# GpSimd's combinations of x and the first blocks' low parts in instructions half and a third as long

**Profile.** How to read it: one execution, slowest core, us unless ns; L and a number is a source line. 1 busy time by engine, 2 the same in 40 slices (tenths; PEclk the granted TensorE clock), 3 DMA queues, 4 the chain that set the end, 5 groups by cost and what they waited for, 6 DMA issues and landing times.

```text
span 919.6 us, 14651 instructions
## 1 busy us (share of the span) xinstructions
PE 892.9 (97%) x5884; PEld 840.8 (91%) x5884; DVE 683.4 (74%) x874; ACT 502.9 (55%) x769; POOL 364.0 (40%) x301
## 2 busy tenths in 40 slices
PE   8999888999999999999999999999999999999998
PEld 7888777999999999999999998999999999999996
DVE  4666655466766666656664798997999999989987
ACT  4454554344444444444553577877666667666662
POOL 2117123388887778887885223210111011100000
PEclk9998989999999999999999999999999999999999
DMA  9963310022222222223212020002000200000102
GB/s 214 177 162 82 81 24 24 24 82 70 72 70 72 71 70 71 70 69 112 72 46 78 15 92 1 1 1 92 1 1 1 77 15 1 1 1 24 46 35 103
DMA packets 103236, 53.38 MB, mean 58 GB/s; under 512 B 58880, under 2 KB 94720, under 8 KB 103168
## 3 DMA queue, kind: packets, MB, share of 16 engines
q1 hardware_dynamic: 103168, 52.45, 21.2%
HBM read 47.71 MB, written 4.72 MB: 57 GB/s over the span
## 4 chain that ended last, share of the span: by engine, by line
PE 86%; DVE 7%; ACT 3%; SPq 2%; issue 1%; DMA 1%; DVEq 0%; ACTq 0%
PE ps L628 35%; PE ps L679 23%; PE ps L821 19%; PE ps L530 2%; PE ps L755 2%; DVE tmp L1176 1%; SPq L313 1%; PE ps L557 1%; DVE tmp L1350 1%; DVE g_lo L1192 1%; PE ps L621 1%; PE ps L616 1%; DVE tmp L1356 1%; PE ps L617 1%; PE ps L580 1%
## 5 line engine op out<-in xcount | busy, mean ns | idle before, releaser
L628 PE MATMUL ps<-x_hi,w 128*128 128x384 f32 x864 | 232.5, 339 | 0.5 <-DVE tmp L1369 0.3
L821 PE MATMUL ps<-w,g_hi 128*128 128x512 f32 x576 | 177.6, 391 | 0.0
L628 PEld LDWEIGHTS ps<-x_hi,w 128*128 128x128 f32 x864 | 158.8, 190 | 2.9 <-DVE tmp L1369 0.7
L628 PE MATMUL ps<-x_lo,w 128*128 128x384 f32 x432 | 145.7, 337 | 0.0
L454 POOL TENSOR_TENSOR w<-w 128x512 fp32r<-128x512 f32 x32 | 47.2, 1479 | 231.9 <-ACT w L939 231.9
L679 PE MATMUL ps<-x_hi,w 128*128 128x384 f32 x480 | 133.9, 334 | 1.4 <-DVE tmp L1232 1.4
L821 PEld LDWEIGHTS ps<-w,g_hi 128*128 128x128 f32 x576 | 107.4, 188 | 21.0 <-ACT g_hi L1132 0.4
L628 PE MATMUL ps<-g_hi,w 128*128 128x384 f32 x480 | 126.5, 334 | 0.0
L821 PE MATMUL ps<-w,g_lo 128*128 128x512 f32 x288 | 112.1, 392 | 0.0
L1222 DVE TENSOR_TENSOR y<-y,ps 128x384 f32<-128x384 f32 x120 | 65.7, 552 | 59.7 <-PE ps L628 59.7
L679 PE MATMUL ps<-w 128*128 128x384 f32 x540 | 103.4, 334 | 1.2 <-ACT ps L1013 1.2
(11 more groups left out here) (122 smaller groups left out, 1689.8 us busy)
## 6 DMA issues: line engine op xcount, KB each, us to landing
w<-in_moe_w_out SPq DMA_DIRECT2D x32, 256.0 KB, 2.8
out<-y SPq DMA_DIRECT2D x18, 256.0 KB, 2.0
y<-in_q SPq DMA_DIRECT2D x16, 256.0 KB, 4.2
y<-in_k SPq DMA_DIRECT2D x16, 256.0 KB, 4.7
y<-in_v SPq DMA_DIRECT2D x16, 256.0 KB, 3.3
w<-in_moe_w_a SPq DMA_DIRECT2D x16, 256.0 KB, 3.0
w<-in_moe_w_b SPq DMA_DIRECT2D x16, 256.0 KB, 3.4
w<-in_moe_w_in SPq DMA_DIRECT2D x16, 256.0 KB, 3.8
```

The costliest lines, as they stand in the source:

```text
L628: last = nc.tensor.matmul(dst, left, right, start=n == 0, stop=n == 3 * len(pairs) - 1)
L821: last = nc.tensor.matmul(out_bank(n), left[:, 2 * (m % 2) + e, u * P:(u + 1) * P], w[:, slot2(fp), right, DC * HALF + e * D:DC * HALF + ( ...
```

**Timings so far.**

| what | value |
|---|---|
| median of three runs | 919.94 us (919.65 to 920.44) |
| profiled execution | 922.66 us, its span 919.6 us |
| TensorE busy | 892.9 us (97%) |
| VectorE busy | 683.4 us (74%) |
| ScalarE busy | 502.9 us (55%) |
| GpSimd busy | 364.0 us (40%), 301 instructions |

**Reference program.**

```python
x = attention(q, k, v)          # 4 batches, 8 heads, 576 positions, in chunks of 64
x = (x @ w_a) * (x @ w_b) @ w_out          # 2304 tokens, 512 -> 1536 -> 512
h = x @ w_in                               # 512 -> 2048
g = (a0 + a1*h + a2*h*h + a3*h*h*h) / (1 + |b0|*|h| + |b1|*h*h + 1e-6)
out = g @ w_out2                           # 2048 -> 512
```

**Modification.** GpSimd makes the same values from the same operands in the same order, in shorter instructions. Each of the eight instructions of make_t1, make_t2 and make_t4 and each of the four of rest_t is cut in two of 384 columns (`by_half`), of which the second carries the semaphore's increment. rest_ws for the first two blocks (n = 0 and 1) is made in pieces of 256 columns (`HALF`): two, two and three in place of the three instructions; from n = 2 on it is as before. `sums`, `rest_wo`, `rest_w2` and everything on the other engines stay.

```diff
                 for i, (at, to) in enumerate(W_CUTS):
                     pool.wait_ge(ws_hi_done, 3 * n + i + 1)
-                    nc.gpsimd.tensor_tensor(w[:, w_slot(n), LO, at:to], raw_w(n, at, to), w[:, w_slot(n), HI, at:to],
-                                            ALU.subtract).then_inc(ws_ready, 1)
+                    pieces = [(at, to)] if n >= 2 else [(c, c + HALF) for c in range(at, to, HALF)]
+                    for start, stop in pieces:
+                        last = nc.gpsimd.tensor_tensor(w[:, w_slot(n), LO, start:stop], raw_w(n, start, stop),
+                                                       w[:, w_slot(n), HI, start:stop], ALU.subtract)
+                    last.then_inc(ws_ready, 1)
...
+            def by_half(to, one, two, op):
+                nc.gpsimd.tensor_tensor(to[:, 0, :], one[:, 0, :], two[:, 0, :], op)
+                return nc.gpsimd.tensor_tensor(to[:, 1, :], one[:, 1, :], two[:, 1, :], op)
+
             def make_t1(pair):
                 made, raw, (t1, t2, t4) = T_MAKES * pair, x_raw(pair), t_raw(pair)
                 pool.wait_ge(ab_done, 2 * G1)
-                nc.gpsimd.tensor_tensor(raw, x_block(x_hi, pair, 0, 1), x_block(x_lo, pair, 0, 1), ALU.add).then_inc(t_made, 1)
+                by_half(raw, x_block(x_hi, pair, 0, 1), x_block(x_lo, pair, 0, 1), ALU.add).then_inc(t_made, 1)
...
             def rest_t(pair, i):
                 raw, hi, lo = t_parts(pair, i)
                 pool.wait_ge(t_hi_done, T_OPS * pair + T_ORDER.index(i) + 1)
-                nc.gpsimd.tensor_tensor(lo, raw, hi, ALU.subtract).then_inc(t_ready, 1)
+                by_half(lo, raw, hi, ALU.subtract).then_inc(t_ready, 1)
```

More of the change, by code:

```diff
@@ L459, in make_t1 @@
                 pool.wait_ge(ab_done, 2 * G1)
-                nc.gpsimd.tensor_tensor(raw, x_block(x_hi, pair, 0, 1), x_block(x_lo, pair, 0, 1), ALU.add).then_inc(t_made, 1)
+                by_half(raw, x_block(x_hi, pair, 0, 1), x_block(x_lo, pair, 0, 1), ALU.add).then_inc(t_made, 1)
                 pool.wait_ge(t_made, made + 1)
-                nc.gpsimd.tensor_tensor(t1, raw, x_block(x_hi, pair, 0, 0), ALU.subtract).then_inc(t_made, 1)
+                by_half(t1, raw, x_block(x_hi, pair, 0, 0), ALU.subtract).then_inc(t_made, 1)
                 pool.wait_ge(t_made, made + 2)
-                nc.gpsimd.tensor_tensor(t1, t1, x_block(x_lo, pair, 0, 0), ALU.subtract).then_inc(t_made, 1)
+                by_half(t1, t1, x_block(x_lo, pair, 0, 0), ALU.subtract).then_inc(t_made, 1)
             def make_t2(pair):
                 made, raw, (t1, t2, t4) = T_MAKES * pair, x_raw(pair), t_raw(pair)
-                nc.gpsimd.tensor_tensor(t4, x_block(x_hi, pair, 1, 1), x_block(x_lo, pair, 1, 1), ALU.add).then_inc(t_made, 1)
+                by_half(t4, x_block(x_hi, pair, 1, 1), x_block(x_lo, pair, 1, 1), ALU.add).then_inc(t_made, 1)
                 pool.wait_ge(t_made, made + 4)
-                nc.gpsimd.tensor_tensor(t2, t4, t1, ALU.subtract).then_inc(t_made, 1)
-                nc.gpsimd.tensor_tensor(raw, t4, raw, ALU.subtract).then_inc(t_made, 1)
+                by_half(t2, t4, t1, ALU.subtract).then_inc(t_made, 1)
+                by_half(raw, t4, raw, ALU.subtract).then_inc(t_made, 1)
             def make_t4(pair):
@@ L475, in make_t4 @@
                 pool.wait_ge(t_made, made + 6)
-                nc.gpsimd.tensor_tensor(t4, x_block(x_hi, pair, 1, 0), t2, ALU.subtract).then_inc(t_made, 1)
+                by_half(t4, x_block(x_hi, pair, 1, 0), t2, ALU.subtract).then_inc(t_made, 1)
                 pool.wait_ge(t_made, made + 7)
-                nc.gpsimd.tensor_tensor(t4, t4, x_block(x_lo, pair, 1, 0), ALU.add).then_inc(t_made, 1)
+                by_half(t4, t4, x_block(x_lo, pair, 1, 0), ALU.add).then_inc(t_made, 1)
             def rest_t(pair, i):
```

**Estimate beforehand.** Between 60 and 155 us TensorE waits for VectorE, which takes turns with GpSimd by whole instructions, and then loses clock. Stall savings less 0.7 us given back make 12.8 us: 919.94 - 12.8 = 907.1 us, range 904.4 to 911.2 (70 in 100).

**Outcome.** Run time went down by 1.4%.

The changed kernel takes 906.65 us (median of four runs, 906.51 to 909.21) against 919.82 us for the kernel before (four runs): ratio 0.9862, 95% interval 0.9844 to 0.988, so 13.2 us or 1.4% faster. The prediction was 907.1 us.

> The changed kernel itself once more, on the same chip as the kernel above, to compare the two and to see how much the kernel before spreads there: ratio to before about 0.986, 906.6 us.

What follows compares the result with a forecast made beforehand.

Steps and rivals of the forecast that it cites:

- stall A: TensorE's wait at 67.0 to 70.79 us: saves 5.4 or 1.5 us by outcome; the middle, 3.4 us, was taken.
- The hold of a piece: Time from a GpSimd instruction's start until the waiting VectorE instruction really begins: 1.71 us for 768 columns, 0.86 for 384.
- stall C: TensorE's wait at 110.6 to 113.39 us: shrinks from 2.78 to 1.09 us, saving 1.69 us plus 1.67 of clock.
- the good outcome: At stall A, VectorE's L1170 gets through before GpSimd's second piece: stall 1.2 us, 2.56 + 2.87 = 5.4 us saved.
- D: TensorE's wait around 121 to 124 us: shrinks from 3.1 to 1.4 us, saving 1.69 us plus 1.67 of clock.
- F: TensorE's wait at 141.6 to 144.1 us: shrinks from 2.5 to 0.8 us, saving 1.70 us plus 1.67 of clock.
- G: TensorE's wait at 151.0 to 152.5 us: two pieces block two VectorE instructions instead of one blocking one; 0.05 us saved.
- What is given back: VectorE's third step comes earlier and falls into GpSimd's longer run: 1.0 us of waits less 0.32 slack, 0.7 us lost.
- The price of 1.67 us a stretch: Engine-busy stretches behind stalls C, D and F, at clock 0.51 for 3.4 us, lose 1.67 us each; shorter stalls regain it.
- The first rival: GpSimd's queued second piece wins over the waiting VectorE instruction, so waits lengthen: 921.5 to 923.2 us, 6 in 100.
- the second: Rival: delays shrink as worked out but the clock still falls: 913.5 us; 18 in 100 for 911.2 and above.
- the third: Rival: the saving is taken up later, by stalls at 175 to 186 us or a load: 919 to 920.5 us, 6 in 100.

Runs made afterwards that it cites:

- the uneven cut: The changed kernel with GpSimd's first combination cut into 320 and 448 columns instead of 384 and 384: 908.72 us, ratio 0.9883.
- the last one: Kernel before, with whole GpSimd instructions timed into VectorE's gaps, third block in short pieces, ScalarE's roundings moved behind its rounding of g: 898.26 us, ratio 0.9766.

**Why the prediction was right.**

The mechanism was right: the engines take turns by whole instructions, halving them halves the hold, and short stalls keep the clock. Of the sum, the term for stall A was mis-sized in two of its parts, and the closeness of the whole is partly luck, as shown below. The steps, each against what the trace shows.

**The hold of a piece.** The form of 384 columns, estimated at 0.86 us, measured at stall C:

```profile
102.98 1.02 POOL L461 TENSOR_TENSOR w<-w 128x384 fp32r<-128x384 f32 x1 [16.35 <-ACT w L951]
103.11 1.43 DVE L1183 TENSOR_TENSOR tmp<-tmp,sinv 128x512 f32<-128x512 f32 x1
...
104.56 1.27 DVE L1199 TENSOR_TENSOR g_lo<-tmp,g_hi 128x384 fp32r<-128x384 f32 x1
...
106.58 0.41 PE L564 MATMUL ps<-tmp 64*64 64x64 f32 x13 [1.17 <-DVE x_lo L1160]
```

103.11 + 1.43 - 0.69 - 102.98 = 0.87 us. L1199 really began at 104.56 + 1.27 - 0.55 = 105.28, 2.30 us after GpSimd's start; worked out were 110.40 - 108.17 = 2.23. The rest of TensorE's wait is 1.17 us, forecast 1.09.

**The stalls that were to remain:** A 1.21 us (forecast 1.2 in the good outcome), C 1.17 (1.09), D 1.5 (1.4), F 0.85 (0.8). A came out at its good end, by 0.01 us of start; the forecast took the middle of two outcomes that exclude each other, 3.4 us, and 4.82 were measured. That is the term most off, by 1.4 us.

At its good end 5.4 us had been worked out, 2.56 for the stall and 2.87 for the clock. The stall is right (3.76 - 1.21 = 2.55), the clock is not. On the chain that ended last it is worth 2.29 - 1.32 = 0.97 us in the matmuls behind the stall and 1.11 - 0.67 = 0.44 in the scores after them, 1.41 in all: from there the chain goes over ScalarE and VectorE, and TensorE's slower work costs nothing. The rest, 0.86 us, is a meeting for which the prediction has no term: in the next step VectorE's normalisation took 2.15 us at 78.32 and takes 1.22 at 72.92, and the instruction of eight columns before it 1.02 instead of 0.95. 2.55 + 0.97 + 0.44 + 0.86 = 4.82.

**G wins nothing**, as forecast:

```profile
135.74 0.94 DVE L1183 TENSOR_TENSOR tmp<-tmp,sinv 128x512 f32<-128x512 f32 x1
136.60 1.07 DVE L1199 TENSOR_TENSOR g_lo<-tmp,g_hi 128x384 fp32r<-128x384 f32 x1
...
137.73 0.44 PE L762 MATMUL ps<-g_hi,w 128*128 128x384 f32 x1 [1.49 <-DVE g_lo L1199]
```

Against the earlier trace rows L1183 is faster (0.94, was 1.48 us) and L1199 slower (1.07, was 0.55). TensorE waits 1.49 us, before it was 1.50.

**What is given back** is real and was sized too small. VectorE's third step now falls into GpSimd's sums, which the earlier trace rows show ending just ahead of it:

```profile
80.04 0.73 POOL L432 TENSOR_TENSOR w<-w 128x256 f32<-128x256 f32 x1
80.09 0.72 DVE L1177 TENSOR_SCALAR ssum<-ssum 128x8 f32<-128x8 f32 x1
...
81.08 1.06 DVE L1183 TENSOR_TENSOR tmp<-tmp,sinv 128x512 f32<-128x512 f32 x1
...
82.06 1.09 DVE L1199 TENSOR_TENSOR g_lo<-tmp,g_hi 128x384 fp32r<-128x384 f32 x1
...
83.89 0.41 PE L564 MATMUL ps<-tmp 64*64 64x64 f32 x13 [1.07 <-DVE x_lo L1160]
```

The three waits are 0.56, 0.37 and 0.54 us, together 1.47 where 1.0 was forecast, and TensorE lost 1.07 us where 0.7 was.

**The clock** kept its full level after all four stalls, the largest of which is 1.5 us. C and D together gave 6.34 us (forecast 6.72), F and its stretch 3.24 (3.37 with its clock, 0.05 for G). The price of 1.67 us a stretch nearly holds here, since TensorE stays on the chain: of the 6.34 us of C and D 1.61 and 1.63 are the shorter stalls and 3.10 the clock, where 3.34 were forecast. With the uneven cut the clock fell after 2.28 us.

The length of a stall alone does not decide it, though. These two are the wait for k near 22 us, in the kernel with the uneven cut and in the last one:

```profile
22.20 1.53 PE L540 MATMUL ps<-ident,y 128*128 128x128 f32 x8 [1.77 <-DMA y<-in_k]
```

```profile
22.09 1.09 PE L547 MATMUL ps<-ident,y 128*128 128x128 f32 x8 [2.17 <-DMA y<-in_k]
```

After 1.77 us the clock fell (mean 0.57 from 22.2 to 26.2 us), after 2.17 us it stayed full. In all profiles of this case, from 20 us on, it stayed after every single wait of up to 1.57 us and fell around every one of 2.28 us and more. How long it stays low varies too: around the same wait at A it was 6.8 us in the kernel before (3.76 us) and 3.4 us in the one with short low parts alone (3.77 us). What decides between is not shown.

The errors nearly cancel: A 1.4 more than forecast, the give-back 0.4 worse, C to F 0.6 less, in all 13.27 us against 12.8. That the median came within 0.5 us of the forecast is therefore partly luck, and the second measurement, 908.03 us, is 0.9 us on its other side. The first rival (GpSimd's queue goes first) is refuted by every meeting shown; the second (the clock falls all the same) by the clock line; the third (taken up later) by the constant distance behind 155 us. GpSimd's longer run cost nothing there either, as forecast.

**What to carry to other kernels.**

Where GpSimd and VectorE work at the same time on data in SBUF, look for VectorE instructions that take longer than their like (here 2.14 us where 0.69 is usual): the surplus is the rest of a whole GpSimd instruction, and it counts where TensorE waits for that one VectorE instruction. Cutting GpSimd's instructions bounds the wait by one piece, but each following VectorE instruction waits anew, and a kernel that gets ahead runs into meetings that it did not have. Timing GpSimd's work into VectorE's gaps removes the waits whole: it won 2.0% here, where shorter instructions won 1.4%. Price a wait of TensorE together with the clock: around each of 2.28 us and more it fell, and where TensorE stayed on the chain that cost nearly as much again (1.6 us behind a stall shortened by 1.6 us at F). Where the chain went on over other engines, half of that price never reached the time.

**What the runs showed of the hardware.**

VectorE gets its turn between two GpSimd instructions even where no wait stands between them. Which of the two is first can hang on 0.01 us of start, and that decided 1 us of waiting. A fill by GpSimd, which reads nothing, did not hold up VectorE's two-input instructions (0.69 and 0.55 us beside it), but held up an eight-column tensor_scalar for 0.44 us. After single waits of TensorE of 1.2 to 1.5 us the granted clock stayed at 2.4 GHz, around those of 2.28 us and more it was at 1.2 GHz for some 3.4 us, in two cases for 6.8 us; between them a wait of 1.77 us lost it and one of 2.17 us did not.
